# Block means on TensorE from 96-row value tiles, early keys in long runs, and weights held back for the first gather

**Profile.** How to read it: one execution, slowest core, us unless ns; L and a number is a source line. 1 busy time by engine, 2 the same in 40 slices (tenths; PEclk the granted TensorE clock), 3 DMA queues, 4 the chain that set the end, 5 groups by cost and what they waited for, 6 DMA issues and landing times.

```text
span 539.4 us, 9586 instructions
## 1 busy us (share of the span) xinstructions
PE 513.6 (95%) x3866; PEld 441.3 (82%) x3866; DVE 263.7 (49%) x434; ACT 221.2 (41%) x405; POOL 88.9 (16%) x123
## 2 busy tenths in 40 slices
PE   6599997799999999999999999999999999999997
PEld 5478876688998989999888888888888888888885
DVE  4457868668675866647762222243222234222222
ACT  3347655565676664545552222143222233222221
POOL 5563112112553022361010000000000000000000
PEclk8779999999999999999999999999999999999999
DMA  9988878895779858678410000130000012000002
GB/s 207 209 198 181 161 161 263 278 374 186 274 239 354 290 154 298 211 287 274 156 40 0 1 0 1 32 125 0 1 0 1 2 39 79 0 1 0 1 0 78
DMA packets 83393, 69.53 MB, mean 129 GB/s; under 512 B 47344, under 2 KB 67824, under 8 KB 82968
## 3 DMA queue, kind: packets, MB, share of 16 engines
q1 hardware_dynamic: 79896, 57.36, 36.2%
q0 software_dynamic: 3456, 11.60, 6.2%
HBM read 58.88 MB, written 10.06 MB: 128 GB/s over the span
## 4 chain that ended last, share of the span: by engine, by line
PE 85%; DMA 5%; DVE 3%; SPq 3%; issue 1%; POOL 1%; ACT 1%; DVEq 0%; POOLq 0%
PE psum L933 26%; PE psum L935 26%; PE psum L934 25%; DMA x_rows_sb<-x_rows,gather_tab 1%; DMA mean_rows<-v_mean 1%; SPq L376 1%; PE psum L781 1%; PE psum L927 1%; PE psum L719 1%; PE psum L1036 1%; DMA v_blk<-in_v 1%; PE psum L761 1%; POOL v_blk L581 1%; DMA k_side<-in_k 1%; PE psum L741 1%
## 5 line engine op out<-in xcount | busy, mean ns | idle before, releaser
L1747 DVE TENSOR_TENSOR h_sq<-h_relu 128x512 f32<-128x512 f32 x48 | 33.2, 692 | 140.2 <-ACT h_relu L1315 140.2
L1315 ACT ACTIVATE h_relu<-psum 128x512 f32<-128x512 f32 x48 | 28.7, 597 | 145.8 <-PE psum L935 145.8
L933 PE MATMUL psum<-wb_hi,h_hi 128*128 128x512 f32 x208 | 82.5, 397 | 0.1
L935 PE MATMUL psum<-wb_hi,h_lo 128*128 128x512 f32 x208 | 81.1, 390 | 0.0
L934 PE MATMUL psum<-wb_lo,h_hi 128*128 128x512 f32 x208 | 81.0, 389 | 0.0
L933 PE MATMUL psum<-x_hi,win_hi 128*128 128x512 f32 x192 | 74.9, 390 | 0.0
L935 PE MATMUL psum<-x_hi,win_lo 128*128 128x512 f32 x192 | 74.8, 389 | 0.0
L934 PE MATMUL psum<-x_lo,win_hi 128*128 128x512 f32 x192 | 74.7, 389 | 0.0
L933 PE MATMUL psum<-x_hi,wa_hi 128*128 128x256 f32 x224 | 63.8, 285 | 0.4 <-DVE x_lo L1651 0.4
L934 PE MATMUL psum<-x_lo,wa_hi 128*128 128x256 f32 x224 | 63.4, 283 | 0.0
L935 PE MATMUL psum<-x_hi,wa_lo 128*128 128x256 f32 x224 | 63.4, 283 | 0.0
(11 more groups left out here) (209 smaller groups left out, 844.4 us busy)
## 6 DMA issues: line engine op xcount, KB each, us to landing
w_raw<-in_moe_w SPq DMA_DIRECT2D x56, 512.0 KB, 5.9
win_raw<-in_moe_w_in POOLq DMA_DIRECT2D x8, 512.0 KB, 6.8
w_raw<-in_moe_w_out SPq DMA_DIRECT2D x8, 512.0 KB, 4.1
k_side<-in_k SPq DMA_DIRECT2D x16, 192.0 KB, 3.6
q_side<-in_q SPq DMA_DIRECT2D x16, 192.0 KB, 4.7
v_blk<-in_v SPq DMA_DIRECT2D x3, 1024.0 KB, 6.6
v_win<-in_v SPq DMA_DIRECT2D x16, 192.0 KB, 3.4
x_rows<-x_all SPq DMA_DIRECT2D x8, 384.0 KB, 6.0
```

The costliest lines, as they stand in the source:

```text
L933: pe.matmul(o, l_hi, r_hi, start=start, stop=False)
L935: return pe.matmul(o, l_lo, r_hi, start=False, stop=stop)
L1315: act.activation(h_relu[f % 2][:, :], ps_h2[:, f % 2, :], ACT.Relu).then_inc(relu_made, 1)
L1747: dve.tensor_tensor(h_sq[f % 2][:, :], h_relu[f % 2][:, :], h_relu[f % 2][:, :], ALU.mult)\
```

**Starting point.**

- profiled execution: 541.23 us, span 539.4 us
- granted clock of TensorE, mean: 0.983
- TensorE busy: 513.6 us, 95%
- VectorE, ScalarE, GpSimd busy: 263.7, 221.2, 88.9 us
- DMA: 69.53 MB, mean 129 GB/s
- chain that ended last: PE 85%, DMA 5%, DVE 3%, sync queue 3%

**Reference program.**

```python
B, H, S, D = 2, 8, 768, 64; block, window = 32, 16          # attention
k_sum = k.reshape(B, H, nb, block, D).max(axis=3)           # nb = 24 blocks of a head
v_sum = v.reshape(B, H, nb, block, D).mean(axis=3)
scores_l = scale * q @ k^T, masked to |i - j| < window
scores_s = scale * q @ k_sum^T + log(block)
a = softmax(concat[scores_l, scores_s])
out = a @ concat[v, v_sum]
...
# mixture of experts: N=1536 rows of 512; top-1 of 8 experts by a cosine router,
# out[rows of e] = gate * (relu(x[rows of e] @ w1[e]) @ w2[e])
...
# dense: relu(x @ w_in)**2 @ w_out
```

**Patch.**

- The padding of a window goes from 15 to 16 rows on either side, so a window is exactly 96 rows and one strided load of each head fills all 12 windows of it (`load_windows`; the first and the last head need two). There are four `v_win` slots in a ring in place of two and two.
- The sums of pairs 0 to 3 are made by TensorE: each of the 24 window tiles of a pair is multiplied with `sel`, two columns of ones that pick the two blocks of 32 rows in the middle of the window (`sum_blocks`); VectorE copies the result, TensorE turns it with the identity into rows 96 to 119 (`lay_means`), and ScalarE copies it into `v_win` (`place_means`). GpSimd spreads it over the other query tiles (`spread`).
- The sums of pairs 4 to 7 are still halved by GpSimd, in two chunks of 96 rows, and laid by TensorE with columns of the identity. There is no `mean_dram`.
- Keys and queries of pairs 0 to 3 are loaded with rows 6p to 6p+5 on partition p, 1,536 bytes in one run, into `k_raw`, `q_raw`. A copy regroups them: pair 0 by VectorE and ScalarE, pairs 1 to 3 by GpSimd. After the turn, the copies out of PSUM write with a stride of 6 to restore the order.
- The order of the head is new: the first turns of pair 1 stand ahead of and between the scores of pair 0, `scores` waits for the block keys only before the block columns, and of `turn_pair` the second half comes first.
- The sync queue holds the third and fourth chunk of the first expert's weights (of `w1`) until the first gather has landed. Before, it held them until that gather was issued.

```diff
-SUM0 = 96
-PAD = WIN - 1
+PAD = WIN
+NEAR = QS + 2 * PAD
+SUM0 = NEAR
...
+        k_raw = [sb(f"k_raw{i}", [P, 2, TILES, D], scope=early) for i in range(2)]
+        q_raw = [sb(f"q_raw{i}", [P, 2, TILES, D], scope=early) for i in range(2)]
...
+        ps_sums_t = psum[:, 6, GT * 2 * VW:GT * 2 * VW + NSUM]
...
+            load_raw(0)
+            load_raw(1)
+            load_windows(0)
+            load_raw(2)
+            sp.dma_start(tau_sb[:, 0:1], tau.broadcast_to([P, 1])).then_inc(tau_loaded, 16)
+            load_windows(1)
+            load_raw(3)
+            load_windows(2)
+            load_windows(3)
+            load_turned(4)
+            load_blocks(2)
+            load_windows(4)
+            store_x(0)
...
                     if first and c == PIECES // 2:
-                        sp.wait_ge(gather_issued, 1)
+                        sp.wait_ge(gathered, 32)
                     elif first and c == PIECES:
                         store_x(PAIRS - 2)
-                        sp.wait_ge(gathered, 32)
...
+            def sum_blocks(pair):
+                wait_windows(pair)
+                for i in range(SUBS):
+                    for hh in range(2):
+                        mm = pe.matmul(ps_sums_t[D * hh:D * hh + D, 2 * i:2 * i + 2],
+                                       v_win[pair % VSLOTS][0:NEAR, i, hh, 0:D], sel[0:NEAR, :],
+                                       start=True, stop=True)
+                mm.then_inc(blocks_summed, 1)
...
+                pe.wait_ge(sums_moved, pair + 1)
+                pe.matmul(ps_means(pair)[SUM0:P, :], sum_t[:, :], ident[:, :], start=True, stop=True).then_inc(means_laid, 1)
...
                 turn_probs(it, par, 0)
                 scores(*nxt, 0)
-                if fills:
-                    fill(it + 1, par, 0)
-                values(it, par, 0)
-                if pair > 0:
-                    turn_pair(pair - 1)
-                if fills:
-                    fill(it + 1, par, 1)
-                if pair > 0:
-                    wait_turned(pair)
+                fill(it + 1, par, 0)
+                values(it, par, 0, sums=pair + 1)
+                turn_pair(pair - 1, lay=pair + 1)
+                fill(it + 1, par, 1)
+                wait_turned(pair)
+                pe.wait_ge(means_placed, pair + 2)
                 turn_probs(it, par, 1)
...
+            def place_means(pair):
+                subs = SUBS // 2 if pair == 0 else 1
+                act.wait_ge(means_laid, pair + 1)
...
+                act.copy(v_win[pair % VSLOTS][SUM0:COLS, 0:subs, :, 0:D],
+                         ps_means(pair)[SUM0:COLS, :].rearrange("p (h d) -> p h d", h=2).unsqueeze(1)
+                             .broadcast_to([NSUM, subs, 2, D])).then_inc(means_placed, 1)
...
+            def regroup(pair):
...
+                    pool.tensor_copy(side[par][:, :, :, :].rearrange("p j h d -> p h j d"), raw[par][:, :, :, :])\
+                        .then_inc(regrouped, 1)
...
+            regroup(2)
+            spread(0)
+            regroup(3)
+            spread(1)
+            spread(2)
+            sum_chunk(2)
+            spread(3)
+            sum_chunk(3)
+            for pair in range(4, PAIRS):
+                spread(pair)
```

More of the change, by code:

```diff
@@ L31 @@
 CH = P
+RAW = 4
+PESUM = 4
+VSLOTS = 4
+VCH = 4
+VROWS = B * H * NSUM // VCH
 NEG = -float(1 << 30)
@@ L118, in build @@
         v_win = [sb(f"v_win{i}", [COLS, SUBS, 2, VW], scope=one) for i in range(4)]
-        k_t = [sb(f"k_t{i}", [P, PAD + S + SUM0 - QS], scope=one) for i in range(2)]
+        k_t = [sb(f"k_t{i}", [P, PAD + S + PAD], scope=one) for i in range(2)]
         q_t = [sb(f"q_t{i}", [P, S], scope=one) for i in range(2)]
@@ L129, in build @@
         x_all = sb("x_all", [P, PAIRS, TILES, CH], scope=one)
-        v_mean = sb("v_mean", [P, 3, D], scope=one)
+        v_mean = sb("v_mean", [VROWS, VCH, D], scope=one)
+        sel = sb("sel", [P, 2], scope=one)
+        sum_t = sb("sum_t", [P, 32], scope=one)
         emb_sb = sb("emb_sb", [E, DM], scope=one)
@@ L159, in build @@
         slot_id = sb("slot_id", [P, HB], scope=one)
[L160 removed]
+        sb("filler", [P, (96256 - 95000) // 4 + 30 - 64], scope=one)
         hots = ExitStack()
@@ L207, in build, with ps_means @@
         ps_emb = psum[:, 6, 0:KC * E]
+        ps_sums_t = psum[:, 6, GT * 2 * VW:GT * 2 * VW + NSUM]
+        def ps_means(pair):
+            return psum[:, 6 if pair == 0 else 4, GT * P:GT * P + 2 * D]
         def ps_logit_t(bank):
@@ L251, in build @@
         v_loaded = [sem(f"v_loaded{i}") for i in range(4)]
-        vb_loaded = [sem(f"vb_loaded{i}") for i in range(3)]
-        mean_made = sem("mean_made")
-        means_loaded = [sem(f"means_loaded{i}") for i in range(4)]
+        vb_loaded = [sem(f"vb_loaded{i}") for i in range(VCH)]
+        means_made = sem("means_made")
+        k_regrouped = sem("k_regrouped")
+        q_regrouped = sem("q_regrouped")
+        k_regrouped_pool = sem("k_regrouped_pool")
+        q_regrouped_pool = sem("q_regrouped_pool")
+        blocks_summed = sem("blocks_summed")
+        sums_moved = sem("sums_moved")
+        means_laid = sem("means_laid")
+        means_placed = sem("means_placed")
         means_spread = sem("means_spread")
-        means_stored = [sem(f"means_stored{i}") for i in range(3)]
         emb_loaded = sem("emb_loaded")
@@ L337, in build, with v_windows @@
         out_stored = sem("out_stored")
[L339 to L343, removed]
+        q_rows = q.rearrange("b h (p j) d -> p (b h) (j d)", p=P)
+        k_rows = k.rearrange("b h (p j) d -> p (b h) (j d)", p=P)
+        q_tiles = q.rearrange("b h (j p) d -> p (b h) j d", p=P)
+        k_tiles = k.rearrange("b h (j p) d -> p (b h) j d", p=P)
+        v_blocks = v.rearrange("b h (n t) d -> (b h n) (t d)", t=BLOCK).rearrange("(c p) x -> p c x", p=VROWS)
+        def v_windows(head, row, rows, sub0, subs):
+            return bass.AP(v.tensor, v.offset + (head * S + sub0 * QS + row - PAD) * D,
+                           [[D, rows], [QS * D, subs], [1, D]])
         w1_view = w1.rearrange("e (k p) (c f) -> e c p k f", p=P, c=PIECES)
@@ L358, in _, with load_raw @@
         def _(sp):
-            def load_qk(pair):
+            def load_raw(pair):
                 par = pair % 2
-                for dst, src, loaded, turned in ((k_side, k_heads, k_loaded, 2), (q_side, q_heads, q_loaded, 3)):
-                    if pair >= 2:
-                        sp.wait_ge(qk_filled, 3 * (pair - 2) + turned)
+                for dst, src, loaded, copied, copied_pool in (
+                    (k_raw, k_rows, k_loaded, k_regrouped, k_regrouped_pool),
+                    (q_raw, q_rows, q_loaded, q_regrouped, q_regrouped_pool),
+                ):
+                    if pair == 2:
+                        sp.wait_ge(copied, 1)
+                    elif pair > 2:
+                        sp.wait_ge(copied_pool, pair - 2)
+                    sp.dma_start(dst[par][:, :, :, :].rearrange("p h j d -> p h (j d)"),
+                                 src[:, 2 * pair:2 * pair + 2, :]).then_inc(loaded[par], 16)
@@ L364, in load_qk, with load_turned, load_windows @@
+            def load_turned(pair):
+                par = pair % 2
+                for dst, src, loaded, turned in ((k_side, k_tiles, k_loaded, 2), (q_side, q_tiles, q_loaded, 3)):
+                    sp.wait_ge(qk_filled, 3 * (pair - 2) + turned)
                     for hh in range(2):
                         sp.dma_start(dst[par][:, :, hh, :], src[:, 2 * pair + hh, :, :]).then_inc(loaded[par], 16)
[L367 to L371, removed]
+            def load_windows(pair):
+                slot = pair % VSLOTS
+                if pair >= VSLOTS:
+                    sp.wait_ge(pv_done, 2 * (pair - VSLOTS) + 2)
@@ L381, in load_means @@
[L381 to L391, removed]
@@ L404, in _ @@
[L404 to L419, removed]
@@ L420, in _ @@
-            for par in range(2):
-                load_near(PAIRS // 2 - 1, par, free=True)
-                load_means(PAIRS // 2 - 1, par)
+                    head = 2 * pair + hh
+                    if head == 0:
+                        sp.wait_ge(edge_made, 1)
+                        sp.dma_start(dst[PAD:NEAR, 0:1, hh, 0:D], v_windows(head, PAD, NEAR - PAD, 0, 1))\
+                          .then_inc(v_loaded[slot], 16)
+                        sp.dma_start(dst[0:NEAR, 1:SUBS, hh, 0:D], v_windows(head, 0, NEAR, 1, SUBS - 1))\
+                          .then_inc(v_loaded[slot], 16)
+                    elif head == B * H - 1:
+                        sp.dma_start(dst[0:NEAR, 0:SUBS - 1, hh, 0:D], v_windows(head, 0, NEAR, 0, SUBS - 1))\
+                          .then_inc(v_loaded[slot], 16)
+                        sp.dma_start(dst[0:NEAR - PAD, SUBS - 1:SUBS, hh, 0:D],
+                                     v_windows(head, 0, NEAR - PAD, SUBS - 1, 1)).then_inc(v_loaded[slot], 16)
+                    else:
```

(226 more changed lines are left out.)

144 lines of the change are left out of this document (75 added, 69 removed).

**Outcome.** New time over old: 1.0155, so slower.

The kernel became slower. The changed one took 550.33 us (median of 4 runs, 549.76 to 555.48) beside 542.73 us (540.4 to 543.08): ratio 1.0155, interval 1.0120 to 1.0191. Twelve further executions of the same code gave 1.0083 (1.0049 to 1.0117); so the loss is about 0.8 to 1.5%, 4.5 to 8.4 us, and the two sets differ by more than their intervals say.

The account below looks back on a forecast made before the run. TensorE was taken to bound the first 102 us from 30 us on, after a 4.77 us wait. A 12 us gain less 5 and 2 us left 5.5, plus 2.5 at the gather: 8, from 542.7 to 534.5 us, range 529.5 to 540.0.

Parts of the forecast that it names:

- The first values product at 17 us, 12 us earlier: Head: pair 0's first product with the values was put at about 17 us instead of 29.06, gain about 12 us.
- That this lead is a gain of the pairs behind it: Pairs after the head: of the 12 us gain, 5 to 6 us were to arrive at pair 4 and the gather.
- Block sums at 0.9 us a pair: TensorE, pairs 1 to 3: 24 added matmuls each, about 0.9 us, priced from 24 of the values product at 0.92 us.
- Laying and placing at 0.3 us a pair: Block means: laying and placing them was to add 0.3 us on each of seven pairs.
- 2 us more for the earlier pairs, at a clock of 0.67 and with DMA full: Earlier pairs: running while the clock is granted at 0.67 and DMA engines are full was estimated to cost 2 us.
- Holding the weights wins 2.5 us at the gather, and the held chunks are needed over 10 us later: First gather: holding half of the 2 MB of weights was to bring 7.02 us near 4.5, 2.5 us won.
- The 437 us of expert and dense matmuls stay as they are: Behind the first 102 us: the 437 us of expert and dense matmuls were to be untouched by the change.
- The slower end, 545 us: Late GpSimd regroup copies and strided moves delay spread means; steps grow 1.5 us for eight pairs, 545 us; slower: 0.05.

**Why the prediction was wrong.**

**The main cause: the work that makes the block means on TensorE costs more than the wait that it removes.** With 66 of the 72 block-sum matmuls of pairs 1 to 3 left out, and nothing else changed, the kernel went from 1.0083 to 0.9999 of the kernel before. With the second chunk of block rows also loaded early it took 0.9935. So the two together are worth 8.0 us, more than the loss of 4.5 us in the same set of runs; the split into 4.6 and 3.5 us rests on two sets and is known to about 2 us.

The profiles before and after give the account up to the last pair, whose first values product came 4.6 us later than before. The first product of all came 9.84 us earlier. Of this, 2.6 us went at once, mostly to work that TensorE had formerly done ahead of its wait. The block sums of pairs 1 to 3 took 4.3 us (1.42 each, start to next start). The steps from pair to pair grew by a further 4.3 us over seven steps, about 0.6 each; laying the means stands in each of them. The late load of the second chunk took 3.3 us: a stall of 2.23, and 1.06 for a lower clock behind it (6.69 us from the first to the second values product of pair 4, and 5.63 with the chunk loaded early). Sums and longer steps, 8.6 us, are more than the 7.3 us that were left of the lead.

Forecast were 8 us faster; measured were 4.5 to 8.4 us slower. Step by step:

- *The first values product at 17 us, 12 us earlier.* The mechanism was right: the store and reload of the means, behind which the sync queue held the keys that TensorE waited for, is gone, and the product started at 19.22 us instead of 29.06, 9.84 us earlier (between 16.96 and 20.25 in the other executions of the new head). No run separates this from the earlier loads of the keys.
- *That this lead is a gain of the pairs behind it.* This step failed. An earlier start is worth only what TensorE has not already done by then. In the kernel before it had made the first half of the scores of pair 1 and turned the first keys of pair 2 ahead of the product; in the changed one both follow it. The stretch from the first to the second half of pair 0 went from 5.47 to 9.45 us, 4.0 us more. Moved work is 2.4 of it, block sums of pair 1 are 1.4, and 1.3 is a new wait for a move of keys; the higher clock of the changed kernel in the rest of this stretch gave 1.1 back. The lead was 5.86 us at the second half of pair 0 and 0.59 us at pair 3, and pair 4 started 2.51 us late, where 5 to 6 us of lead had been forecast.
- *Block sums at 0.9 us a pair.* Mis-sized. The row of the values product that served as the price shows 24 instructions, but the program has 12 matmuls there: each fp32 matmul of these two kinds stands as two in the profile. The 24 block-sum matmuls stand as 48, and took 1.50 us on the chain. That they stream 2 columns and not 65 saved almost nothing: 1.50 / 48 is 31 ns, and the values product's 0.85 / 24 is 35 ns. The Trainium skill, in "TensorE: Matmul & The Clock Gate", under "Back-to-back issue gap", gives an isolated matmul of 1 to 64 columns one issue floor of about 25 ns. The trace agrees that few columns save next to nothing, at 31 ns each in this stream.
- *Laying and placing at 0.3 us a pair.* Mis-sized too: the step without block sums is 8.89 us where it was 8.13, so 0.76 us. The mean over the seven steps is about 0.6 us. The laying itself is 0.34 us on the chain; the rest is the wait for the copy of the turned output, 0.56 us where it was 0.26 or less, and small gaps, since the laying now stands between the two halves of that turn. No run separates these parts.
- *2 us more for the earlier pairs, at a clock of 0.67 and with DMA full.* No such loss showed: over the first 60 us the mean granted clock was 0.91 in the changed kernel and 0.86 in the kernel before.
- *No term at all for the late chunk.* The load of the second chunk of block rows stands behind the keys and queries of pair 6 in the sync queue. GpSimd halves it for 5.04 us before it spreads the means of pair 4, and TensorE waited 2.23 us and then ran at a lower clock. Loaded early, the stall was gone from the trace. With the sums out this made the kernel 3.5 us faster; with the sums in, at 1.0126 of the kernel before, no gain is shown.
- *Holding the weights wins 2.5 us at the gather, and the held chunks are needed over 10 us later.* The first half was right: the gather took 4.18 us and not 7.02. The second half failed. The chunk that hurt was not one of the held two but the fifth, queued behind them, and who needed it first was not TensorE but VectorE, whose program splits it before it copies the router's logits. TensorE waited 3.52 us for those logits. With the hold undone in the changed kernel that wait was gone and one of 3.3 us for the gather was back, at 1.0103 (1.0057 to 1.0150). The hold alone in the kernel before moved the turned rows 3.4 us forward and gave it all back in the same way: 1.0006 (0.9980 to 1.0032).
- *The 437 us of expert and dense matmuls stay as they are.* Nearly: from the turned logits to the end the changed kernel took 3.0 us longer (432.8 for 429.8), of which 2.3 us are matmuls at the lower clock behind the 3.52 us wait.
- *The slower end, 545 us.* It named late spread means at every pair and steps longer by 1.5 us. A late spread held TensorE once, at pair 4, and through the late chunk. The step from pair 2 to 3 was longer by 0.76 us, and the one with block sums, from pair 1 to 2, by 2.0 us (10.39 for 8.43). It blamed strided moves and regroup copies, for which TensorE waited only 1.3 us (one move of keys) and 0.9 us (GpSimd's first regroup), and gave 5% to what happened.

What stays open: why the first four executions, 0.7% above the twelve later ones, had a lower granted clock (0.981 beside 0.989); how the growth of 0.6 to 0.76 us a pair divides; and whether the sums and the late chunk add up.

**What to carry to other kernels.**

Removing a wait early in a pipeline pays only up to the point where the bound engine would have been anyway: count its work in the stretch before and after, and the difference in waits, not the start of one event. Price many tiny matmuls by their number of instructions as the profile counts them, not by columns, and weigh them against idle VectorE or GpSimd time. When a load is delayed, follow every chunk queued behind it, and in each engine's program order what stands behind the instruction that reads it.

**What the runs showed of the hardware that was not expected.**

- fp32 matmuls of 2 columns followed each other at 31 ns (1.50 us for 48 records), those of 65 columns at 35 ns (0.85 us for 24), at full clock.
- In the changed kernel, stalls of 2.2 and 3.5 us on TensorE were followed by stretches at the lower clock: 256-column matmuls 0.21 us apart instead of 0.12 for 5.3 us after the second one. That added 2.3 us to the stall of 3.5. In the run with the hold alone the stall of 3.4 us was followed by a granted clock of 0.71 from 112 to 116 us and full clock after. Not every stall did this: with the hold undone, one of 2.4 us at 65 us was followed by a granted clock of 1.00 from 65 to 73 us, and with the sums left out, one of 2.7 us at 113 us by 1.00 from 116 to 124 us.
- The same head started its first values product between 16.96 and 20.25 us in six profiled executions, with a granted clock from 0.80 to 1.00 over the first 20 us; single profiles of this kernel can't be compared by their ends within some 3 us.
